# Two tiles of queries at a time through an attention's pipeline of stages

**Profiler page.** How to read it: one execution, slowest core, us unless ns; L and a number is a source line. 1 busy time by engine, 2 the same in 40 slices (tenths; PEclk the granted TensorE clock), 3 DMA queues, 4 the chain that set the end, 5 groups by cost and what they waited for, 6 DMA issues and landing times.

```text
span 836.6 us, 14178 instructions
## 1 busy us (share of the span) xinstructions
PE 812.1 (97%) x5089; PEld 722.3 (86%) x5089; DVE 435.8 (52%) x948; ACT 374.6 (45%) x672; POOL 426.3 (51%) x249
## 2 busy tenths in 40 slices
PE   8999969999999999999999999998999999999996
PEld 5666648999999999888988889987998998998985
DVE  6887765777655576357334334347334334334332
ACT  4889882654555565342342342353234233333320
POOL 1460010011110149997677677676788677677612
PEclk9999988999999999999999999999999999999999
DMA  5667642663876622322212212211332321311001
GB/s 182 233 237 243 211 176 65 200 192 46 265 260 205 214 78 75 100 78 77 75 51 80 72 51 80 72 51 51 81 121 75 91 61 51 99 53 50 1 1 76
DMA packets 32651, 93.73 MB, mean 112 GB/s; under 512 B 7112, under 2 KB 7496, under 8 KB 32592
## 3 DMA queue, kind: packets, MB, share of 16 engines
q1 hardware_dynamic: 30192, 85.08, 32.3%
q0 software_dynamic: 2400, 7.87, 3.1%
HBM read 86.63 MB, written 6.30 MB: 111 GB/s over the span
## 4 chain that ended last, share of the span: by engine, by line
PE 92%; DVE 4%; issue 1%; ACT 1%; DMA 1%; POOL 0%; DVEq 0%; ACTq 0%; POOLq 0%
PE ps L1678 30%; PE ps L1663 28%; PE ps L1591 11%; PE ps L1605 11%; PE ps L1485 3%; PE ps L1497 3%; PE ps L1511 3%; PE ps L1525 1%; PE ps L1433 1%; PE ps L1580 1%; DVE h L1393 1%; DMA xg<-x_rows,idx_all 1%; DVE x_late L1336 1%; DVE x_early L1336 1%; ACT arena L638 0%
## 5 line engine op out<-in xcount | busy, mean ns | idle before, releaser
L1678 PE MATMUL ps<-ring,h 128*128 128x512 f32 x1152 | 267.4, 390 | 0.0
L1678 PEld LDWEIGHTS ps<-ring,h 128*128 128x128 f32 x1152 | 215.9, 188 | 43.8
L1663 PE MATMUL ps<-x_early,ring 128*128 128x384 f32 x896 | 178.6, 337 | 0.8 <-DVE blocks L1388 0.7
L1663 PEld LDWEIGHTS ps<-x_early,ring 128*128 128x128 f32 x896 | 157.9, 188 | 6.7 <-POOL ring L586 1.0
L586 POOL TENSOR_TENSOR ring<-tsum,ring 128x1024 fp32r<-128x1024 f32 x32 | 79.8, 2494 | 97.7 <-ACT ring L772 97.7
L580 POOL TENSOR_TENSOR ring<-raw,ring 128x1024 fp32r<-128x1024 f32 x32 | 106.6, 3330 | 20.6 <-ACT ring L767 20.6
L1591 PE MATMUL ps<-x1T,ring 128*128 (+1 forms) x768 | 102.7, 286 | 1.5 <-DVE x1T L1272 1.5
L1605 PE MATMUL ps<-hT,ring 128*128 128x256 f32 x768 | 102.3, 284 | 0.0
L1663 PE MATMUL ps<-x_late,ring 128*128 128x384 f32 x448 | 95.7, 341 | 4.5 <-DVE blocks L1378 4.5
L1591 PEld LDWEIGHTS ps<-x1T,ring 128*128 128x128 f32 x768 | 97.6, 195 | 1.7 <-issue 1.7
L1393 DVE SCALAR_TENSOR_TENSOR h<-blocks,h 128x1536 fp32r<-128x1536 f32 x32 | 71.8, 2244 | 48.3 <-ACT h L829 48.3
(11 more groups left out here) (186 smaller groups left out, 903.0 us busy)
## 6 DMA issues: line engine op xcount, KB each, us to landing
raw<-wts SPq DMA_DIRECT2D x128, 512.0 KB, 3.7
win<-qkv SPq DMA_DIRECT2D x32, 320.0 KB, 3.1
win<-qkv SPq DMA_DIRECT2D x8, 384.0 KB, 4.6
x_rows<-xrow SPq DMA_DIRECT2D x12, 256.0 KB, 3.0
xrow<-consts SPq DMA_DIRECT2D x1, 768.0 KB, 4.2
xg<-x_rows,idx_now POOLq DMA_INDIRECT x14, 5.1
result<-acc,tokd POOLq DMA_INDIRECT x12, 3.2
idx_all<-token_of SPq DMA_DIRECT2D x10, 0.5 KB
```

The source lines that it names most:

```text
L1663: ins = nc.tensor.matmul(ps[:, bank, 0:HT], mixed(q, wp, op, k), rows[xp][:, k0 + k, :], start=(first and k == 0 and m == 0), stop=(k == 1 ...
L1678: ins = nc.tensor.matmul(ps[:, t, :], h2[:, q % 2, hp_, i, t * P:t * P + P], w2(wp, 2 * j + i, 0, DM), start=(j == 0 and i == 0 and m == 0 ...
```

**Timings so far.**

- time, median of 3 (lowest, highest): 834.13 us (832.9, 834.87)
- the profiled execution: its time, its span: 838.47 us, 836.6 us
- attention, from the first scores to the last transposes of the chain of waits: 9.03 to about 111 us
- busy share of the span: TensorE, VectorE, ScalarE, GpSimd: 97%, 52%, 45%, 51%
- busy from 60 to 100 us: TensorE, VectorE, ScalarE: 39.58, 30.31, 34.65 us of 40
- mean granted TensorE clock from 60 to 100 us: 1.00

**Task.**

```python
scores = scale * np.matmul(q, k.transpose(0, 1, 3, 2))      # batch 2, heads 8, sequence 768, head_dim 64
keep = is_global | is_local                                  # 8 global keys, 96 local keys
scores = np.where(keep, scores + bias, -1e9)                 # bias = -slope(head) * distance
a = np.exp(scores - scores.max(-1, keepdims=True))
a = a / (a.sum(-1, keepdims=True) + 1e-9)
x = np.matmul(a, v)                                          # 1536 tokens x 512
logits = xn @ en.T / tau                                     # xn, en: x and expert embeddings, normalised
# top-1 of 8 experts: out = gate * (relu(x @ w1[e]) @ w2[e]), 512 -> 1024 -> 512
# then all 4 experts of a second mixture on the result, weighted by domain_probs
```

**Change tried.** All stages take two tiles of queries per step. The two products share bank 6 and are copied out by one instruction; the two turns share bank 7; the sums of two tiles are reduced, and their reciprocals taken, by one instruction each. The probabilities and their transposes have four places instead of two, and the windows of both batches have places of their own. Counted in steps of two tiles, the transposes are one step behind the scores, the products two, the turn three, the normalising four. On the last two tiles the products and the turns go to separate banks. Declarations of buffers, the loading of windows and the other path of the kernel are left out here, and of the functions that are written anew only the new lines are shown.

```diff
-WPLACES = QKV + WLEN[0]
+WPLACES = 2 * QKV
 DUO = NT
+TWOS = DUO // 2
...
-            return QKV if w == 0 and b else WOFF[w]
+            return b * QKV + WOFF[w]
...
-        def pipeline(eng, stages, beside=None, closing=None, after=None):
+        def pipeline(eng, stages, beside=None):
+            def pair(hp, start):
+                for now in range(TWOS):
                     for stage, behind in stages:
                         if now >= behind:
                             stage(hp, now - behind)
                         elif not start:
+                            stage(hp - 1, now - behind + TWOS)
                     if start and beside and now in beside:
                         beside[now]()
+            pair(0, True)
             with eng.Fori(1, HP - 1) as hp:
+                pair(hp, False)
+            pair(HP - 1, False)
+            for now in range(TWOS, 2 * TWOS):
+                for stage, behind in stages:
+                    if now - behind < TWOS:
                         stage(HP - 1, now - behind)
+        def apart(hp, m):
+            return isinstance(hp, int) and hp == HP - 1 and m == TWOS - 1
         def banks(hp, i):
+            if apart(hp, i // 2):
+                return 2 * (i % 2), 0, 2 * (i % 2) + 1, 0
+            return 6, i % 2 * P, 7, i % 2 * (P + 2 * E)
...
+                        pr = tb[:, i % 4, hh, :]
+                        ins = nc.scalar.activation(pr, pr, ACT.Exp, bias=nmax[:, i % 4, hh:hh + 1], scale=-1.0,
                                                    accum_out=sums[:, i, hh, 0:1])
                     ins.then_inc(probs_ready, 1)
-                pipeline(act, [(copy_out, 3), (exp_probs, 0), (copy_probs, 1)])
+                def first_probs(hp, m):
+                    exp_probs(hp, 2 * m)
+                def second_probs(hp, m):
+                    exp_probs(hp, 2 * m + 1)
+                def copy_probs(hp, m):
+                    for i in (2 * m, 2 * m + 1):
+                        act.wait_ge(transposed, hp * DUO + (i + 1))
+                        if started(hp * DUO + (i - 3)):
+                            act.wait_ge(pv_done, hp * DUO + (i - 3))
+                        nc.scalar.copy(pt[:, i % 4], ps[:, 4 + i % 2, :].rearrange("p (h c) -> p h c", h=2)).then_inc(
+                            probsT_ready, 1)
+                def copy_out(hp, m):
+                    two = hp * TWOS + m
+                    if started(two - 1):
+                        act.wait_ge(turned, two - 1)
+                    at = m % 2 * 2
+                    if apart(hp, m):
+                        for i in (2 * m, 2 * m + 1):
+                            act.wait_ge(pv_done, hp * DUO + (i + 1))
+                            nc.scalar.copy(oT[:, at + i % 2, :], ps[:, banks(hp, i)[0], 0:P]).then_inc(oT_ready, 1)
+                    else:
+                        act.wait_ge(pv_done, hp * DUO + (2 * m + 2))
+                        nc.scalar.copy(oT[:, at:at + 2, :],
+                                       ps[:, 6, 0:2 * P].rearrange("p (n c) -> p n c", n=2)).then_inc(oT_ready, 1)
+                pipeline(act, [(first_probs, 0), (copy_out, 2), (second_probs, 0), (copy_probs, 1)])
...
+                def await_scores(hp, m, a):
+                    n = hp * DUO + (2 * m + a)
                     dve.wait_ge(scores_ready, n + 1)
+                    if started(n - 3):
+                        dve.wait_ge(transposed, n - 3)
+                    if m < 2 and not (isinstance(hp, int) and hp == 0):
+                        dve.wait_ge(bias_ready, 2 * hp if m else 2 * hp - 1)
+                def bias_and_max(m, a):
+                    i = 2 * m + a
+                    v = min(i % TQ, 2) * WK
                     for hh in range(2):
                         ins = nc.vector.tensor_tensor_reduce(
+                            out=tb[:, i % 4, hh, :], in0=ps[:, 2 * a + hh, 0:WK], in1=bias[:, hh, v:v + WK],
+                            scale=-SCALE, scalar=3e38, op0=ALU.add, op1=ALU.min, accum_out=nmax[:, i % 4, hh:hh + 1])
                     ins.then_inc(max_ready, 1)
+                def await_first(hp, m):
+                    await_scores(hp, m, 0)
+                def await_second(hp, m):
+                    await_scores(hp, m, 1)
+                def first_max(hp, m):
+                    bias_and_max(m, 0)
+                def second_max(hp, m):
+                    bias_and_max(m, 1)
+                def next_slopes(hp, m):
+                    if m == TQ // 2:
+                        dve.wait_ge(max_ready, hp * DUO + (2 * m + 2))
                         nc.vector.tensor_scalar(bias[:, :, 0:2 * WK], bias[:, :, 0:2 * WK], 0.25, None,
                                                 ALU.mult).then_inc(bias_ready, 1)
+                    elif m == TWOS - 1:
+                        dve.wait_ge(max_ready, hp * DUO + DUO)
                         nc.vector.tensor_scalar(bias[:, :, 2 * WK:], bias[:, :, 2 * WK:], 0.25, None,
                                                 ALU.mult).then_inc(bias_ready, 1)
-                pipeline(dve, [(await_scores, 0), (denominators, 3), (bias_and_max, 0), (reciprocals, 3),
+                def denominators(hp, m):
+                    two = hp * TWOS + m
+                    dve.wait_ge(probs_ready, hp * DUO + (2 * m + 2))
+                    if started(two - 1):
+                        dve.wait_ge(inv_ready, two - 1)
+                    nc.vector.tensor_reduce(den[:, m % 2, :].rearrange("p (t h) -> p t h", h=2), sums[:, 2 * m:2 * m + 2, :, :],
+                                            AX.X, ALU.add).then_inc(denom_ready, 1)
+                def reciprocals(hp, m):
+                    two = hp * TWOS + m
+                    dve.wait_ge(denom_ready, two + 1)
+                    if started(two - 1):
+                        dve.wait_ge(x_written, hp * DUO + (2 * m - 2))
+                    nc.vector.reciprocal(inv[:, m % 2, :], den[:, m % 2, :]).then_inc(inv_ready, 1)
+                def normalise(hp, m):
+                    two = hp * TWOS + m
+                    dve.wait_ge(inv_ready, two + 1)
+                    for i in (2 * m, 2 * m + 1):
+                        a = i % 2
+                        if a == 0 or apart(hp, m):
+                            dve.wait_ge(turned, two + 1 + a)
+                        turn_bank, at = banks(hp, i)[2:]
+                        for hh in range(2):
+                            nc.vector.scalar_tensor_tensor(
+                                lg[:, hh, i, :], ps[:, turn_bank, at + P + hh * E:at + P + hh * E + E],
+                                inv[:, m % 2, 2 * a + hh:2 * a + hh + 1], lg[:, hh, i, :], ALU.mult, ALU.add)
+                        nc.vector.tensor_tensor(
+                            xrow[:, i, bass.ds(hp * P, P)].rearrange("p (h d) -> p h d", h=2),
+                            ps[:, turn_bank, at:at + P].rearrange("p (h d) -> p h d", h=2),
+                            inv[:, m % 2, 2 * a:2 * a + 2].rearrange("p (h a) -> p h a", a=1).to_broadcast([P, 2, D]),
+                            ALU.mult).then_inc(x_written, 1)
+                pipeline(dve, [(await_first, 0), (denominators, 3), (first_max, 0), (await_second, 0), (reciprocals, 3),
+                               (second_max, 0), (normalise, 4), (next_slopes, 0)],
+                         {1: lambda: keep_embeddings(4), 3: expert_weights})
...
+                def scores(hp, m):
+                    for i in (2 * m, 2 * m + 1):
+                        b, j = divmod(i, TQ)
+                        w = window(j)
+                        n = hp * DUO + i
+                        if j != 1:
+                            pe.wait_ge(win_ready[w][b], hp * 16 + 16)
+                        if started(n - 1):
+                            pe.wait_ge(max_ready, n - 1)
+                        for hh in range(2):
+                            r = slice(hh * D, hh * D + D)
+                            ins = nc.tensor.matmul(ps[:, 2 * (i % 2) + hh, 0:WK], win[r, queries(j, b)],
+                                                   win[r, keys(w, b)], start=True, stop=True)
+                        ins.then_inc(scores_ready, 1)
+                def transposes(hp, m):
+                    for i in (2 * m, 2 * m + 1):
+                        n = hp * DUO + i
+                        pe.wait_ge(probs_ready, n + 1)
+                        if started(n - 1):
+                            pe.wait_ge(probsT_ready, n - 1)
+                        for hh in range(2):
+                            for part in range(2):
+                                c = slice(part * P, part * P + P)
+                                ins = nc.tensor.transpose(ps[:, 4 + i % 2, hh * WK + part * P:hh * WK + part * P + P],
+                                                          tb[:, i % 4, hh, c], ident)
+                        ins.then_inc(transposed, 1)
+                def products(hp, m):
+                    two = hp * TWOS + m
```

(172 more changed lines are left out.)

10 lines of the change are left out of this document (removed).

**Forecast.** TensorE was taken to bound the attention: two tiles in 3.80 us instead of 4.12 save 7.7 us over 24 steps, less 2 to 3 us to fill and drain, a gain of 5 us: 829 us, range 821 to 837.

**Effect.** The kernel needs nearly the same time, 0.42% more.

The changed kernel takes 837.64 us, the median of 7 runs (836.68 to 840.0), against 834.29 us before (832.9 to 835.64, 7 runs). The ratio is 1.0042, with a 95% interval of 1.0032 to 1.0052: slower by 3.4 us.

What follows compares the result with a forecast made beforehand.

Steps and rivals of the forecast that it cites:

- TensorE sets the pace: In the attention, 12 to 110 us, TensorE's chain repeats the scores every 2.06 us; 48 tiles make 98 us.
- 0.32 us of passages: Estimated TensorE time per tile lost where one stage gives way to the next: 0.14, 0.11 and 0.07 us.
- Nearly equal engines and dependencies over two tiles will eat some of it; I keep 3.80: Attention step for two tiles: 4.12 us becomes 3.80, at best 3.6, with ScalarE at about 3.5, just under TensorE.
- The sum: Whole kernel: 7.7 us saved over 24 attention steps, against 2 to 3 us more fill and drain: gain of 5 us.
- Two to three microseconds more to fill and drain: At the attention's ends, the first and last two tiles pass every stage as a pair, costing about 2 to 3 us.
- The strongest way to the other side, 837 us: In the attention, gaps are streaming, the step stays 4.12 us and only the longer drain remains; slower was given 0.18.

**Why the prediction was wrong, though its mechanism was there.**

The forecast was 829 us, 5 us faster; the time was 837.64 us, 3.4 us slower. **The main cause: the change made TensorE's turn wait for VectorE's normalising of the two tiles before, which VectorE reached only after the maxima of scores that TensorE issues after the turn before that. This ring of turn, scores, maxima and normalising took 4.02 us a step and 4.18 on the mean, just what two tiles had taken before (70.99 us before and 71.12 us after for the same 34 tiles), so that what TensorE saved turned into waiting.** With the normalising moved one step forward, three steps behind the scores and nothing else changed, a step fell to 3.88 us on the mean. With no gain in the steps, what the change cost elsewhere decided the sign: a stall of 2.8 us at VectorE's weighting of the experts and 2.0 us more at the end, against 2.2 us won by tile 8.

- *TensorE sets the pace, and a part of its step goes with each passage from one stage to the next, so taking two tiles per stage saves passages: right.* The estimate was 0.32 us of passages in a tile's 2.06 us, and 3.80 us for two tiles. With the ring and the stall both removed, steps in which nothing waited took 3.65 us, 0.47 us less than the 4.12 us of two single tiles: there the estimate was too low. On the mean a step of that kernel took 3.95 us, 0.23 us less than the 4.18 us before, since the products then waited for ScalarE's copies (5.3 us in all). The first tile of a stage costs more than the second: for the scores 0.63 us, then 1.09 − 0.63 = 0.46; for the products 0.60, then 0.45; for the transposes 0.49, then 0.44; for the turn 0.34, then 0.24. The Trainium skill, "TensorEngine Tiling (Array Packing)", section "Key Properties", says that changing the tiling mode drains TensorE; the trace agrees in so far as the two stages with half arrays, scores and products, save most (0.17 and 0.15 us). But the transposes, which also follow a change of mode, save only 0.05 us, and the turn, which follows none, saves 0.10 us; no run here separates the drain from other costs of a passage.
- *"Nearly equal engines and dependencies over two tiles will eat some of it; I keep 3.80": this step failed.* The dependencies were named and not followed. Before, the turn and the normalising of a tile stood in the same step: a turn at 68.15 us was normalised by 69.22 us, and the next turn came at 70.21 us, with 1 us to spare (timeline of the kernel before):

```profile
68.15 0.41 PE L1525 MATMUL ps<-turner,arena 128*128 x2
...
68.94 0.28 DVE L1041 TENSOR_TENSOR xrow<-ps,inv 128x128 f32 x1
```

The change put the turn three steps behind the scores and left the normalising four behind, while both steps share one PSUM bank; so the normalising ended just before the next turn, and VectorE's maxima, which take no part in the turn, came into its path. That VectorE idled 1.5 us of each step hid it: a useless copy that put the normalising off by 0.33 us made the step 0.34 us longer and the kernel 845.73 us, while the same copy behind the normalising left the step at 4.02 us.
- *The sum has no term for other work in the attention: this failed too.* The last multiplication of VectorE's weighting of the experts, 0.21 us before, took 2.17 us, because GpSimd's splitting of weights, started 8 us earlier by earlier loads, ran beside it; two more instructions were stretched, and VectorE lost some 3.3 us. Held up so, VectorE let the turn wait 2.27 us, and TensorE was then granted half its clock for some 3 us, so that a turn and two tiles' scores took 3.24 us instead of 1.65; 2.8 us were lost to the kernel before between tile 8 and tile 12. Doing that work one step earlier, where it delays nothing that is due, took the kernel to 1.0016 of the time before, though the multiplication still took 2.18 us.
- *Two to three microseconds more to fill and drain: right for the drain.* From the scores of tile 46 to the last row written it was 9.19 us before and 11.21 us after. The start was no loss: 2.2 us ahead by tile 8.
- *The strongest way to the other side, 837 us, met the time and not the reason.* It had the step stay at 4.12 us because the gaps were streaming; they were not.

With the normalising three steps behind and the weighting one step earlier the kernel took 830.78 us, 0.9958 of the kernel before (0.9941 to 0.9974): 3.7 us faster, where 5 were forecast. That this is near is in part luck, since its steps took 3.95 us on the mean, not 3.80, and it is another kernel than the one forecast. The sum had the right terms for a pipeline whose stages don't wait for each other; it left out whether they do.

Open: the kernel with the normalising alone moved took 830.01 to 830.33 us in three runs, with a mean granted clock of 0.990 to 0.994, and 834.53 to 836.85 us in seven, with 0.986 to 0.988. So it is likely that the half clock after the stall, which the one trace shows, came in the seven only; no trace of a run without it was kept. Why ScalarE's copies come late once the ring is broken was not tested. Two banks for the turns in turn, which by the order of the code would break the ring without moving the normalising, were not tried, since all eight banks are in use.

**What to carry to other kernels.**

When the stages of a pipeline are shifted against each other, follow every buffer with one place around: from the engine that fills it, to the one that frees it, and through all that this second engine does first in its own order. If that order holds work that depends on the next fill, the buffer closes a ring, whose length bounds the step even though every engine in it shows idle time. The test is cheap: a useless instruction put on the ring lengthens the step by what it delays, put beside it by nothing.

**What the runs showed of the hardware that was not expected.**

- A VectorE multiplication of 128x48 elements took 0.21 us with GpSimd idle, and 2.16 to 2.18 us in four kernels in which it met a GpSimd subtraction of 128x1024 elements, each time until about 0.1 us after the end of that (24.48 + 2.17 against 24.23 + 2.35 us). In the two kernels with the useless copy it met a GpSimd conversion of 128x1024 and took 0.78 and 0.72 us, again until just after its end (26.91 + 0.78 against 26.59 + 1.04 us). VectorE's update of 128x1024 biases took 0.68 us alone and 1.43 us beside GpSimd. The Trainium skill, "GPSIMD Engine Reference", section "Specifications", says that GpSimd shares its SBUF interfaces with VectorE and that VectorE's instructions with two SBUF inputs contend; the trace agrees for the multiplication, which has two such inputs, and shows that the wait can be nearly as long as the whole GpSimd instruction (1.96 of 2.35 us).
- After TensorE had waited 3.41 us, its granted clock was 0.50, 1.2 of 2.4 GHz, until about 38 us, and sixteen records of products took 2.00 us instead of 1.12. After a wait of 2.27 us it was 0.50 from 30 to 32 us, and scores of two tiles took 1.98 us from start to start of the next stage instead of 1.06. A stall of VectorE was so paid twice.
